# Keys and queries issued from ScalarE's queue, and a new order of the drain, in a kernel of banded attention and two MLPs

## The chip, the core and the metric

The kernel runs on one core of a Trainium2 chip, as one launch. Its time is the device time of that launch in microseconds (us). The profile comes from one further execution of the same program.

## What is computed

The reference takes q, k and v (2 batches, 8 heads, 768 positions, 64 features each), applies attention with a causal local band of `n_local` = 96 and `n_global` = 8 global columns, and sends the result through two MLPs, 512 to 2048 to 512. Everything is float32.

```
scores = scale * q @ k^T + bias            # bias: -slope[head] * distance
scores = where(keep, scores, -1e9)         # keep: is_global or (0 <= rel < n_local)
a = exp(scores - max(scores)); a = a / (sum(a) + 1e-9)
x = (a @ v) laid out as (1536 tokens, 512)
h = x @ w_in;  x = (h * sigmoid(h)) @ w_out
h = x @ w_in2; y = (h * clip(h + 3, 0, 6) / 6) @ w_out2
```

## The kernel before

**Tiles and groups.** The 16 (batch, head) pairs are taken two heads at a time, which makes 8 head pairs (`NPAIR`), each with 6 tiles of 128 queries (`NT`). That gives 48 tiles `u`, 24 pairs of tiles `r`, and 12 groups of four tiles `m` (`NM`). A tile needs only 256 key columns (its own block, the block before, and the global columns), so a tile costs two matmuls of 128x256 for the scores, a biased maximum on VectorE (`negated`, L648), two exponentials on ScalarE (`exps`, L883), up to four transposes on TensorE (`turn_probs`, L1138), a copy out of PSUM (`copy_t`, on ScalarE L894 or VectorE L668) and the matmuls with v (`values`, L1165).

**The inverses.** The rows of probabilities aren't divided by their sums. Instead the inverses of the sums of a group are transposed on TensorE (`turn_inverses`, L1149), copied to `turned` by VectorE (`copy_rows`, L662), written to a small DRAM tensor `inv_rows` (`rows_out`, L290, 8 rows of 512 bytes) and read back, repeated over 64 partitions for each head, as `inverses` (`rows_in`, L296, two DMAs). VectorE then multiplies the group's output by them (`x_scaled`, L674). In the loop over m, `x_scaled(m - 3)` stands right behind `copy_rows(m - 1)`, so a group's rows have about two turns of the loop for their way out and back. The times at which `copy_rows` ends, and those of `x_scaled`, are therefore the two ends of this trip.

**Queues.** SyncE (SP) issues nearly all DMAs in program order, and a wait in it stops all that follow. In the loop over m it runs: wait for `turned`, issue `rows_out(m)`; if `QK_AT` names m, wait for `s_done` and issue the keys and queries of head pair it (L214, L217); wait for `inv_out`, which tells that the rows are in DRAM; issue `rows_in(m)`; if `V_AT` names m, wait for `pv_done` and issue the values (L227); then a load of w_in (`WI_AT`, L232) or of w_out (`WO_AT`, L237). Keys, queries and values have two buffers each, so the load for head pair it can start once the last use of pair it - 2 is done. ScalarE issues three DMAs of queries at the very start and none after.

**The drain.** After the loop, TensorE starts step 0 of the first MLP while attention's last groups finish. The MLP uses a Strassen-Winograd form with seven products per step, in the order P1, P2, P6, P5, P7, P3, P4 (`product`, L1193), each with x as a sum of two parts, `x_hi` and `x_lo`. Product P7 reads the piece T3, and P4 reads T4. The pieces T1 to T4 are sums that GpSimd forms in `x_t`. In before, GpSimd makes `x_lo` of B11, B21, T2 and T1 (`X_WORK`) and VectorE makes those of B22, T3 and T4 (`x_low`, L618). `c_sum` (L624) adds product results on VectorE; P4 waits for `c_ok`, the count of the second `c_sum`, and for `x_lo` of T4.

**After the drain** come 32 steps of products and down projections (L1193, L1279, L1280, L1288), the first of them in part under the drain. The change touches none of these.

Of the kernel before, what the change touches and what calls it, by code (L numbers as in the profile page):

```python
# [14 lines left out]
NPAIR = NB * NH // 2  # L15
NT = S // P
# [7 lines left out]
HALF = TB // P  # L24
# [13 lines left out]
          7: (("h", 0, 1),), 8: (("l", 0, 1),), 9: (("s", 1, 0), ("s", 1, 1)), 10: (("s", 1, 2), ("s", 1, 3)),  # L38
          11: (("h", 1, 0),), 12: (("l", 1, 0),), 13: (("h", 1, 1),), 14: (("l", 1, 1),), 15: (("o", 0, 0),)}
X_WORK = {16: (("s", 0, 0), ("s", 0, 1)), 17: (("h", 0, 0), ("s", 1, 0)), 18: (("h", 1, 0), ("s", 1, 1)), 19: (("l", 0, 0),),  # L40
          20: (("l", 1, 0),), 21: (("h", 2, 0), ("h", 3, 0)), 22: (("l", 2, 0),), 23: (("l", 3, 0),)}


QK_AT = {0: 3, 2: 4, 3: 5, 5: 6, 6: 7}
V_AT = {1: 2, 2: 3, 4: 4, 5: 5, 7: 6, 8: 7}
WI_AT = {1: (1,)}
WO_AT = {3: (0,), 6: (1,)}

# [20 lines left out]
def at_least(eng, sem, value):  # L71

    if isinstance(value, int) and value <= 0:
        return
    eng.wait_ge(sem, value)


def build(nc, qT, kT, v, w_in1, w_out1, w_in2, w_out2, counts, inv_rows, out):
    outer = ExitStack()
    with outer:  # L80
# [138 lines left out]
        def load_qk(sp, it):  # L219
            load_k(sp, it)  # L220
            load_q(sp, it)
# [4 lines left out]
        def load_v(sp, it):  # L226
            sp.dma_start(v_raw[it % 2][:, :, :, :], v[it]).then_inc(v_in[it % 2], 16)  # L227
# [30 lines left out]
        @block.sync  # L258
        def _(sp):
            sp.dma_start(words[:, :], counts).then_inc(words_in, 16)  # L260
            sp.dma_start(k_raw[0][:, 0:K_FIRST], kT[0][:, 0:K_FIRST]).then_inc(k_first, 16)
            sp.dma_start(k_raw[0][:, K_FIRST:KW], kT[0][:, K_FIRST:KW]).then_inc(k_in[0], 16)

            sp.wait_ge(k_first, 16)
            load_k(sp, 1)

            def first_w():
                for s in range(2):
                    load_wi(sp, s)
                    load_wo(sp, s)  # L270

            def banded():

                sp.wait_ge(k_in[1], NQK)
                load_v(sp, 0)
                load_wi(sp, 0)

                def next_qk(it):
                    sp.wait_ge(s_done, HALF * (it - 1))
                    load_qk(sp, it)  # L280

                def next_v(it):
                    if it > 1:
                        sp.wait_ge(pv_done, HALF * (it - 1))
                    load_v(sp, it)


                def rows_out(m):
                    sp.wait_ge(turned_kept, m + 1)
                    sp.dma_start(inv_rows[m].rearrange("h (u q) -> (h u) q", q=P), turned[:, m % 2, :]).then_inc(inv_out, 16)  # L290

                def rows_in(m):
                    sp.wait_ge(inv_out, 16 * (m + 1))
                    at_least(sp, x_ok, m - 1)
                    for h in range(2):
                        sp.dma_start(inverses[D * h:D * h + D, m % 2, :],  # L296
                                     inv_rows[m, h].partition_broadcast(D)).then_inc(inv_in[m % 2], 16)

                next_qk(2)
                next_v(1)  # L300
                for m in range(NM):
                    rows_out(m)
                    if m in QK_AT:
                        next_qk(QK_AT[m])
                    rows_in(m)
                    if m in V_AT:
                        next_v(V_AT[m])
                    for s in WI_AT.get(m, ()):
                        load_wi(sp, s)
                    for s in WO_AT.get(m, ()):  # L310
                        load_wo(sp, s)

            def general():
                load_v(sp, 0)
                with sp.Fori(1, NPAIR) as it:
                    sp.wait_ge(a_pv, 2 * NT * it)
                    sp.dma_start(k_raw0[:, 0:KW], kT[it]).then_inc(k_in[0], 16)
                    sp.dma_start(q_raw0[:, :], qT[it]).then_inc(q_in[0], 16)
                    sp.dma_start(v_raw0[:, :, :, :], v[it]).then_inc(v_in[0], 16)
                first_w()  # L320
            either(sp, banded, general)

            def store(b, t):
                sp.wait_ge(y_dve if t % 2 else y_act, HALF * (2 + b) + t // 2 + 1)
                sp.dma_start(out[b, t], y_out[:, t, :]).then_inc(stored, 16)
            load_wi(sp, 2)
            for s in range(2, NSTEP):
                if s + 1 < NSTEP:
                    load_wi(sp, s + 1)
                load_wo(sp, s)  # L330
                if s == 3 * STEPS + 3:
                    for t in range(NT):
                        store(0, t)
            for i, t, cols in LAST:
                dve_before = sum(j < i for j in LAST_DVE)
                if i in LAST_DVE:
                    sp.wait_ge(y_dve, HALF * 3 + dve_before + 1)
                else:
                    sp.wait_ge(y_act, HALF * 3 + i - dve_before + 1)
                sp.dma_start(out[1, t][:, cols], y_out[:, t, cols]).then_inc(stored, 16)  # L340
            sp.wait_ge(stored, 16 * (NT + len(LAST)))
# [186 lines left out]
        def _(dve):  # L528
# [80 lines left out]
            def x_low(blk, i):  # L609

                b = blk % 2
                src = {B11: x_quad(b, 0), B21: x_quad(b, 2), B22: x_quad(b, 3), T1: x_t[:, 0, :, :], T2: x_t[:, 1, :, :],
                       T3: x_t[:, 2, :, :], T4: x_t[:, 3, :, :]}[i]
                dve.wait_ge(x_hi_ok, 7 * blk + i + 1)
                if blk == 0 and i == B22:

                    dve.wait_ge(x_lo_ok, 4)
                nc.vector.tensor_tensor(x_lo[:, i, :, :], src, x_hi[:, i, :, :], ALU.subtract).then_inc(x_lo_ok, 1)  # L618

            def c_sum(s, i, bank, add, product):  # L620
# [55 lines left out]
            def banded():  # L676
                numbers()
                base()

                def negations(r):  # L680
                    u = 2 * r
                    if u % NT == 0 and 0 < u < 4 * NT:
                        dve.wait_ge(bias_ok, 2 * (u // NT))
                    for k in (u, u + 1):
                        negated(k, 0)
                        negated(k, 1)

                negated(0, 0)
                dve.wait_ge(bias_own1, 1)
                negated(0, 1)  # L690
                band_bias()
                negated(1, 0)
                dve.wait_ge(bias_band1, 1)
                negated(1, 1)
                negations(1)
                inverse(0)
                negations(2)
                copy_t(2)
                negations(3)
                inverse(1)  # L700
                copy_t(3)
                for m in range(2, NM):
                    negations(2 * m)
                    inverse(2 * m - 2)
                    if m == 2:
                        copy_rows(0)
                        copy_t(4 * m - 3)
                    inverse(2 * m - 1)
                    if m > 2:
                        copy_t(4 * m - 3)  # L710
                    negations(2 * m + 1)
                    if m > 2:
                        copy_rows(m - 1)
                        x_scaled(m - 3)
                    copy_t(4 * m - 1)
                    if m == 2:
                        copy_rows(1)
                inverse(NR - 2)
                inverse(NR - 1)
                copy_t(NU - 3)  # L720
                x_low(0, B22)
                c_sum(0, 0, 1, p1_c, P2)
                copy_t(NU - 1)
                copy_rows(NM - 1)
                x_scaled(NM - 3)
                x_low(0, T3)
                x_scaled(NM - 2)
                x_low(0, T4)
                c_sum(0, 1, 0, p5_c, P7)
                silu(0, 0)  # L730
                c_sum(0, 2, 1, u2_c, P3)
                for n in range(1, 4):
                    silu(0, n)
                x_scaled(NM - 1)
# [132 lines left out]
        def _(act):  # L867
# [7 lines left out]

            def exps(u):

                at_least(act, pt_done, u - DEEP + 1)
                at_least(act, sum_ok, (u - DEEP) // 2 + 1)
                for h in range(2):  # L880
# [64 lines left out]
            def banded():  # L945
# [30 lines left out]
                keep(0, p1_c, 0, P1)  # L976
                copy_t(NU - 4)
                nc.scalar.activation(warm, three[:, :], ACT.Sigmoid)
                copy_t(NU - 2)
                x_high(0, T3)  # L980
                gated(0, 0)
                keep(0, u2_c, 0, P6)
                x_high(0, T4)
                keep(0, p5_c, 1, P5)
                gated(0, 1)
                gated(0, 2)
                gated(0, 3)
# [393 lines left out]
```

## Time and profile before

| what | value |
|---|---|
| median of 3 runs | 580.64 us |
| lowest and highest run | 579.97 us, 582.3 us |
| profiled execution, its own time | 580.89 us |
| its span in the trace | 578.9 us |
| TensorE busy | 570.8 us (99% of the span) |
| VectorE, ScalarE, GpSimd busy | 367.3, 328.9, 262.6 us |
| keys, queries, values of one head pair | 464.0, 384.0, 704.0 KB |
| one load of w_in or w_out | 512.0 KB |
| starts of `exps` for tiles 16, 22, 28, 34 | 25.24, 33.21, 44.69, 50.61 us |
| granted TensorE clock | 1.00 throughout (2.4 GHz) |

The profiled execution took 0.25 us more than the median. 2.0 us of its time lie outside the span. The trace gives the time of each instruction, what ended an engine's idle time before it, and a chain of work that ended last. A DMA's row is only its issue (the queue's name ends in q); when it lands is told apart.

### The profile page before, as it was taken

To read this page: it belongs to the slowest core of one execution; us is meant where nothing else is said; L and a number is where in the kernel's file an instruction comes from. 1 tells how busy PE (TensorE), PEld (TensorE's weight loads), DVE (VectorE), ACT (ScalarE), POOL (GpSimd) and SP (SyncE) were. 2 spreads that over 40 slices of the span, in tenths; PEclk is the share of its full clock that TensorE was granted. 3 is DMA by queue.
4 is the path that set the end of the run, shared out by engine and by line. 5 is a ranking of instruction groups with operands and counts; after the bars stand their busy time and mean duration, and the time that the engine had idled before them with its cause. 6 is when DMAs were issued, how large, how long until landed. Compare 5 with 4: busy or idle time off the path is not lost.

```text
span 578.9 us, 9619 instructions
## 1 busy us (share of the span) xinstructions
PE 570.8 (99%) x3438; PEld 517.3 (89%) x3438; DVE 367.3 (63%) x681; ACT 328.9 (57%) x639; POOL 262.6 (45%) x259
## 2 busy tenths in 40 slices
PE   9998999999999999999999999999999999999998
PEld 6877889999999999999999999999998999999996
DVE  7887987657545767585555677575459675555331
ACT  7978866554444775444456576455456654555441
POOL 6665856678333036294333316594331354331110
PEclk9999999999999999999999999999999999999999
DMA  7778540322222113213211213222111243211002
GB/s 254 248 246 280 169 162 12 142 72 74 75 72 74 36 37 110 72 40 107 72 50 61 72 31 116 72 67 78 58 54 37 75 172 119 61 49 37 1 1 109
DMA packets 16996, 53.25 MB, mean 92 GB/s; under 512 B 2131, under 2 KB 2739, under 8 KB 16947
## 3 DMA queue, kind: packets, MB, share of 16 engines
q1 hardware_dynamic: 16514, 51.83, 26.4%
q10 hardware_dynamic: 432, 0.79, 0.4%
q8 instruction: 28, 0.46, 0.3%
q14 instruction: 22, 0.17, 0.1%
HBM read 49.41 MB, written 3.19 MB: 91 GB/s over the span
## 4 chain that ended last, share of the span: by engine, by line
PE 86%; DMA 8%; SPq 2%; DVE 1%; ACT 1%; issue 1%; POOL 0%; DVEq 0%; POOLq 0%
PE ps L1193 40%; PE ps L1288 23%; PE ps L1279 15%; PE ps L1280 8%; DMA inv_rows<-turned 7%; SPq L296 1%; DMA inverses<-inv_rows 1%; ACT probs L883 1%; SPq L227 1%; PE ps L1165 1%; DVE negs L648 0%; DVE x_lo L618 0%; DMA words<-in_counts 0%; ACT probsT L894 0%; DVEq L250 0%
## 5 line engine op out<-in xcount | busy, mean ns | idle before, releaser
L434 POOL TENSOR_TENSOR wo_lo<-wo_raw,wo_hi 128x1024 fp32r<-128x1024 f32 x32 | 76.7, 2396 | 236.0 <-ACT wo_hi L943 235.9
L1193 PE MATMUL ps<-x_hi,wi_hi 128*128 128x384 f32 x448 | 150.4, 336 | 0.7 <-DVE x_lo L618 0.7
L1193 PE MATMUL ps<-x_lo,wi_hi 128*128 128x384 f32 x448 | 149.9, 334 | 0.0
L1193 PE MATMUL ps<-x_hi,wi_lo 128*128 128x384 f32 x448 | 149.8, 334 | 0.0
L624 DVE TENSOR_TENSOR c_sb<-ps,p_c 128x384 f32<-128x384 f32 x64 | 35.7, 557 | 152.5 <-PE ps L1193 152.4
L923 ACT ACTIVATE p_c<-ps 128x384 f32<-128x384 f32 x64 | 31.5, 492 | 121.6 <-PE ps L1193 121.6
L1193 PEld LDWEIGHTS ps<-x_hi,wi_hi 128*128 128x128 f32 x448 | 84.1, 188 | 3.0 <-issue 1.3
L1193 PEld LDWEIGHTS ps<-x_hi,wi_lo 128*128 128x128 f32 x448 | 84.1, 188 | 0.5
L1193 PEld LDWEIGHTS ps<-x_lo,wi_hi 128*128 128x128 f32 x448 | 84.1, 188 | 0.0
L1028 ACT ACTIVATE g_hi<-g_f 128x768 fp32r<-128x768 f32 x64 | 50.6, 839 | 46.2 <-DVE g_f L634 25.4
L1288 PE MATMUL ps<-wo_hi,g_lo 128*128 128x512 f32 (+1 forms) x194 | 75.3, 388 | 0.0
L1288 PE MATMUL ps<-wo_lo,g_hi 128*128 128x512 f32 (+1 forms) x194 | 75.3, 388 | 0.0
L606 DVE TENSOR_TENSOR wi_lo<-wi_raw,wi_hi 128x896 fp32r<-128x896 f32 x60 | 75.2, 1291 | 0.0
L1288 PE MATMUL ps<-wo_hi,g_hi 128*128 128x512 f32 (+1 forms) x194 | 75.0, 387 | 0.0
L901 ACT ACTIVATE wi_hi<-wi_raw 128x896 fp32r<-128x896 f32 x60 | 53.6, 938 | 0.0
L1279 PE MATMUL ps<-g_hi,wo_lo 128*128 128x512 f32 x128 | 50.0, 391 | 0.0
L1279 PE MATMUL ps<-g_lo,wo_hi 128*128 128x512 f32 x128 | 50.0, 391 | 0.0
L1279 PE MATMUL ps<-g_hi,wo_hi 128*128 128x512 f32 x128 | 50.0, 391 | 0.0
L883 ACT ACTIVATE probs<-negs,negmax 128x256 f32<-128x256 f32 (+1 forms) x96 | 45.8, 481 | 6.5 <-DVE negmax L648 6.5
L1288 PEld LDWEIGHTS ps<-wo_hi,g_lo 128*128 128x128 f32 x194 | 36.4, 188 | 7.5
L1288 PEld LDWEIGHTS ps<-wo_lo,g_hi 128*128 128x128 f32 x194 | 36.4, 188 | 7.2
L1288 PEld LDWEIGHTS ps<-wo_hi,g_hi 128*128 128x128 f32 x194 | 36.4, 188 | 7.1
(112 smaller groups left out, 1041.3 us busy)
## 6 DMA issues: line engine op xcount, KB each, us to landing
wi_raw<-in_w_in SPq DMA_DIRECT2D x32, 512.0 KB, 3.4
wo_raw<-in_w_out SPq DMA_DIRECT2D x32, 512.0 KB, 3.5
v_raw<-in_v SPq DMA_DIRECT2D x8, 704.0 KB, 5.4
k_raw<-in_kT SPq DMA_DIRECT2D x7, 464.0 KB, 5.7
inverses<-inv_rows SPq DMA_DIRECT2D x24, 128.0 KB, 3.0
out_y<-y_out SPq DMA_DIRECT2D x11, 256.0 KB, 5.7
q_raw<-in_qT SPq DMA_DIRECT2D x6, 384.0 KB, 6.6
q_raw<-in_qT ACTq DMA_DIRECT2D x1, 384.0 KB, 3.8
```

Of the source, the lines that this page charges most:

```text
L227: sp.dma_start(v_raw[it % 2][:, :, :, :], v[it]).then_inc(v_in[it % 2], 16)
L434: nc.gpsimd.tensor_tensor(wo_lo[:, s % 2, :], wo_raw[:, s % 2, :], wo_hi[:, s % 2, :], ALU.subtract).then_inc(wo_lo_ok, 1)
L606: nc.vector.tensor_tensor(wi_lo[:, s % 2, at], wi_raw[:, s % 2, QC + 7 * P * part:QC + 7 * P * part + 7 * P], wi_hi[:, s % 2, at], ALU.sub ...
L624: nc.vector.tensor_tensor(c_sb[:, i, :], p_bank(bank), add[:, :], ALU.add).then_inc(c_ok, 1)
L883: nc.scalar.activation(probs[:, u % DEEP, h, a:256], negs[:, u % 3, h, a:256], ACT.Exp, bias=negmax[:, u % DEEP, h:h + 1], scale=-1.0, acc ...
L901: nc.scalar.activation(wi_hi[:, s % 2, at], wi_raw[:, s % 2, QC + 7 * P * part:QC + 7 * P * part + 7 * P], ACT.Copy).then_inc(wi_hi_ok, 1)
L923: nc.scalar.activation(dst[:, :], p_bank(bank), ACT.Copy).then_inc(kept, 1)
L1028: nc.scalar.activation(g_hi[:, s % 2, f, :], g_f[:, f, :, :].rearrange("p a t -> p (a t)"), ACT.Copy, scale=1.0 if s < NSTEP // 2 else 1.0 ...
L1193: mm = nc.tensor.matmul(p_bank(bank), w[:, s % 2, at], x[:, b, k, :], start=fresh and k == 0 and i == 0, stop=k == 1 and i == 2, skip_grou ...
L1279: nc.tensor.matmul(y_bank(i), wo[:, s % 2, w], g[:, s % 2, c, 0:512], start=first, stop=last)
L1280: mm = nc.tensor.matmul(y_bank(4 + i // 2)[:, 256 * (i % 2):256 * (i % 2) + 256], wo[:, s % 2, w], g[:, s % 2, c, 512:S], start=first and ...
L1288: mm = nc.tensor.matmul(y_bank(t)[:, cols], g[:, s % 2, c, P * t:P * t + P], wo[:, s % 2, DM * c + cols.start:DM * c + cols.stop], start=s ...
```

## The change

Six edits, in their order in the code:

1. GpSimd no longer makes `x_lo` of T1 (`X_WORK` loses entry 23); VectorE makes it, first thing after the last `inverse`.
2. `QK_AT` and `next_qk` go. The loads of keys and queries for head pairs 2 to 7 are issued by ScalarE inside `exps(u)`, ahead of the exponentials of the fifth tile (`u % NT == NT - 2`) of pair it - 2, behind the same wait on `s_done`.
3. On SyncE `rows_in(m)` therefore stands right behind `rows_out(m)`, with the wait for `inv_out` between them. The first `next_v` takes over the wait for `s_done` that `next_qk(2)` had.
4. The load of the second w_out moves from m = 6 to m = 9 (`WO_AT`).
5. On VectorE `x_low` of T3 goes ahead of `copy_rows(11)` and `x_scaled(9)`.
6. On ScalarE in the drain, `x_high` of T3 goes ahead of the last `copy_t`, and the first `gated` goes behind `keep` of P5.

```diff
-          20: (("l", 1, 0),), 21: (("h", 2, 0), ("h", 3, 0)), 22: (("l", 2, 0),), 23: (("l", 3, 0),)}
+          20: (("l", 1, 0),), 21: (("h", 2, 0), ("h", 3, 0)), 22: (("l", 2, 0),)}
-QK_AT = {0: 3, 2: 4, 3: 5, 5: 6, 6: 7}
-WO_AT = {3: (0,), 6: (1,)}
+WO_AT = {3: (0,), 9: (1,)}
...
-                def next_qk(it):
-                    sp.wait_ge(s_done, HALF * (it - 1))
-                    load_qk(sp, it)
                 def next_v(it):
                     if it > 1:
                         sp.wait_ge(pv_done, HALF * (it - 1))
+                    else:
+                        sp.wait_ge(s_done, HALF)
                     load_v(sp, it)
...
-                next_qk(2)
                 next_v(1)
                 for m in range(NM):
                     rows_out(m)
-                    if m in QK_AT:
-                        next_qk(QK_AT[m])
                     rows_in(m)
...
-                if blk == 0 and i == B22:
-                    dve.wait_ge(x_lo_ok, 4)
+                if blk == 0 and i == T1:
+                    dve.wait_ge(x_lo_ok, 3)
...
                 inverse(NR - 2)
                 inverse(NR - 1)
+                x_low(0, T1)
                 copy_t(NU - 3)
                 x_low(0, B22)
                 c_sum(0, 0, 1, p1_c, P2)
                 copy_t(NU - 1)
+                x_low(0, T3)
                 copy_rows(NM - 1)
                 x_scaled(NM - 3)
-                x_low(0, T3)
                 x_scaled(NM - 2)
                 x_low(0, T4)
...
             def exps(u):
+                it = u // NT + 2
+                if u % NT == NT - 2 and it < NPAIR:
+                    act.wait_ge(s_done, HALF * (it - 1))
+                    load_qk(act, it)
...
                 nc.scalar.activation(warm, three[:, :], ACT.Sigmoid)
+                x_high(0, T3)
                 copy_t(NU - 2)
-                x_high(0, T3)
-                gated(0, 0)
                 keep(0, u2_c, 0, P6)
                 x_high(0, T4)
                 keep(0, p5_c, 1, P5)
+                gated(0, 0)
```

On SyncE, in the loop at m = 2 and m = 3, the program before has the rows out, keys, queries, rows in, and the values:

```order
L232 DMA wi_raw<-in_w_in1 128x1024
L290 DMA inv_rows<-turned 8x128
L214 DMA k_raw0<-in_kT 128x928
L217 DMA q_raw0<-in_qT 128x768
L296 DMA inverses<-inv_rows 64x512 x2
L227 DMA v_raw1<-in_v 128x1408
L290 DMA inv_rows<-turned 8x128
L214 DMA k_raw1<-in_kT 128x928
L217 DMA q_raw1<-in_qT 128x768
L296 DMA inverses<-inv_rows 64x512 x2
L237 DMA wo_raw<-in_w_out1 128x1024
```

After the change the same stretch is

```order
L231 DMA wi_raw<-in_w_in1 128x1024
L288 DMA inv_rows<-turned 8x128
L294 DMA inverses<-inv_rows 64x512 x2
L226 DMA v_raw1<-in_v 128x1408
L288 DMA inv_rows<-turned 8x128
L294 DMA inverses<-inv_rows 64x512 x2
L236 DMA wo_raw<-in_w_out1 128x1024
```

Keys and queries are gone from this queue; the values and the weights still stand between one group's rows and the next.

On ScalarE, at tiles 3 to 10, the loads for head pairs 2 and 3 now stand between exponentials (L884; the numbers of lines are those of the changed kernel):

```order
L884 ACTIVATE probs,sums<-negs,negmax 128x256 x2
L213 DMA k_raw0<-in_kT 128x928
L216 DMA q_raw0<-in_qT 128x768
L884 ACTIVATE probs,sums<-negs,negmax 128x256 x4
L884 ACTIVATE probs,sums<-negs,negmax 128x128 x2
L884 ACTIVATE probs,sums<-negs,negmax 128x256 x2
L895 ACTIVATE probsT<-ps 128x512
L884 ACTIVATE probs,sums<-negs,negmax 128x256 x4
L213 DMA k_raw1<-in_kT 128x928
L216 DMA q_raw1<-in_qT 128x768
L884 ACTIVATE probs,sums<-negs,negmax 128x256 x2
```

Before, the same engine ran the exponentials and copies with no DMA between them.

On VectorE, in the drain, before:

```order
L656 RECIPROCAL rinv<-sums 128x2x2 x2
L668 COPY probsT<-ps 128x512
L618 TENSOR_TENSOR x_lo<-x_raw,x_hi 128x768
L624 TENSOR_TENSOR c_sb<-ps,p_c 128x384
L668 COPY probsT<-ps 128x512
L662 COPY turned<-ps 8x128
L674 TENSOR_TENSOR x_raw<-ps,inverses 128x512
L618 TENSOR_TENSOR x_lo<-x_t,x_hi 128x768
L674 TENSOR_TENSOR x_raw<-ps,inverses 128x512
L618 TENSOR_TENSOR x_lo<-x_t,x_hi 128x768
L624 TENSOR_TENSOR c_sb<-ps,p_c 128x384
```

and after:

```order
L651 RECIPROCAL rinv<-sums 128x2x2 x2
L613 TENSOR_TENSOR x_lo<-x_t,x_hi 128x768
L663 COPY probsT<-ps 128x512
L613 TENSOR_TENSOR x_lo<-x_raw,x_hi 128x768
L619 TENSOR_TENSOR c_sb<-ps,p_c 128x384
L663 COPY probsT<-ps 128x512
L613 TENSOR_TENSOR x_lo<-x_t,x_hi 128x768
L657 COPY turned<-ps 8x128
L669 TENSOR_TENSOR x_raw<-ps,inverses 128x512 x2
L613 TENSOR_TENSOR x_lo<-x_t,x_hi 128x768
L619 TENSOR_TENSOR c_sb<-ps,p_c 128x384
```

T1 has come in at the top and T3 has moved above `copy_rows` and both `x_scaled`; T4 and the second `c_sum` still stand behind both.

## Rows read from the trace of the kernel before

**Rows 1.** The page: busy us (share of the span) and instructions of each engine.

```profile
PE 570.8 (99%) x3438; PEld 517.3 (89%) x3438; DVE 367.3 (63%) x681; ACT 328.9 (57%) x639; POOL 262.6 (45%) x259
```

**Rows 2.** Timeline, TensorE: start, duration, operation [idle before <- what ended it].

```profile
39.99 1.79 PE L1114 MATMUL ps<-k_raw,q_raw 64*128 64x256 f32 x16
...
46.18 1.06 PE L1138 MATMUL ps<-ident,probs 128*128 128x128 f32 x8 [0.84 <-ACT probsT L894]
47.17 2.00 PE L1114 MATMUL ps<-k_raw,q_raw 64*128 64x256 f32 x16
...
52.66 1.79 PE L1114 MATMUL ps<-k_raw,q_raw 64*128 64x128 f32 x16
...
56.05 0.63 PE L1138 MATMUL ps<-ident,probs 128*128 128x128 f32 x4 [1.01 <-DVE probsT L668]
...
60.14 1.79 PE L1114 MATMUL ps<-k_raw,q_raw 64*128 64x256 f32 x16 [0.71 <-DVE turned L662]
```

**Rows 3.** Who waited for whom, whole span: us in total, times, longest.

```profile
DVE x_raw L674 <- DMA inverses<-inv_rows: 4.6, 4, 2.1
```

**Rows 4.** The last-ending chain in order of time: start, us, what.

```profile
25.04 5.87 DMA inv_rows<-turned
...
32.68 4.64 DMA inv_rows<-turned
...
50.45 4.17 DMA inv_rows<-turned
...
56.40 4.13 DMA inv_rows<-turned
...
62.31 5.00 DMA inv_rows<-turned
```

**Rows 5.** Timeline, SyncE's queue: start and duration of each issue.

```profile
24.56 0.43 SPq L232 DMA_DIRECT2D wi_raw<-in_w_in  x1
...
38.47 1.39 SPq L237 DMA_DIRECT2D wo_raw<-in_w_out  x1
39.90 0.33 SPq L290 DMA_DIRECT2D inv_rows<-turned  x1
42.68 1.09 SPq L296 DMA_DIRECT2D inverses<-inv_rows  x2
...
74.40 0.47 SPq L290 DMA_DIRECT2D inv_rows<-turned  x1
76.63 1.08 SPq L296 DMA_DIRECT2D inverses<-inv_rows  x2
```

**Rows 6.** Timeline of the drain: two rows of TensorE, two of VectorE.

```profile
79.92 0.41 PE L1193 MATMUL ps<-x_hi,wi_hi 128*128 128x384 f32 x1 [0.72 <-DVE x_lo L618]
...
82.25 0.44 PE L1193 MATMUL ps<-x_hi,wi_hi 128*128 128x384 f32 x1
...
80.17 0.69 DVE L674 TENSOR_TENSOR x_raw<-ps,inverses 128x512 f32<-128x512 f32 x1 [0.40 <-DMA inverses<-inv_rows]
...
81.65 0.55 DVE L624 TENSOR_TENSOR c_sb<-ps,p_c 128x384 f32<-128x384 f32 x1
```

**Rows 7.** Timeline of ScalarE and its queue, and one row of VectorE.

```profile
3.02 0.33 ACTq L217 DMA_DIRECT2D q_raw<-in_qT  x1
...
11.13 0.50 ACT L883 ACTIVATE probs<-negs,negmax 128x256 f32<-128x256 f32 x1
...
43.72 1.06 ACT L943 ACTIVATE wo_hi<-wo_raw 128x1024 fp32r<-128x1024 f32 x1 [2.48 <-DMA wo_raw<-in_w_out]
...
12.24 0.42 DVE L648 CUSTOM_DVE_ANT_0 negs<-ps,m_bias 128x256 f32<-128x256 f32 x1
```

**Rows 8.** DMA queues from 2 to 6 us, then 10 to 16: packets, MB, share of 16 engines.

```profile
q10 hardware_dynamic: 399, 0.74, 56.0%
q1 hardware_dynamic: 308, 0.55, 42.9%
...
q1 hardware_dynamic: 624, 2.38, 99.7%
```

## The prediction, made before the changed kernel had run

> **What bounds the kernel now.** I read the page first. TensorE is busy 99% of the span [rows 1], so only its idle time can be won, and the waits show none of it between the drain and the last output. What the change touches is the first 84 us. There I went to TensorE's timeline and compared equal points of the loop. A turn (one group of four tiles) without a wait takes 52.66 - 47.17 = 5.49 us. Two turns are longer: 47.17 - 39.99 = 7.18 and 60.14 - 52.66 = 7.48 [rows 2]. Together they lose 14.66 - 2 x 5.49 = 3.68 us. The waits inside them end on a VectorE copy, a ScalarE copy and `turned`. In the drain TensorE waits another 0.72 us, for `x_lo` of T3 [rows 6]. So **4.4 us is all that this stage can give back**, and 576.5 us is the floor.
>
> The third view says why VectorE and ScalarE are late. VectorE's `x_scaled` waited 4.6 us in total for `inverses`, up to 2.1 at a time [rows 3], and ScalarE's split of the first w_out waited 2.48 us for its load [rows 7]. Both loads come from SyncE's queue. The chain of waits shows what keeps this queue late: the trip of `inv_rows`, issue to landing, in nearly every turn (5.87, 4.64, 4.17, 4.13, 5.00 us) [rows 4]. SyncE can do nothing during the trip, and then needs 1.1 us for the two `rows_in` and 0.6 for the load behind them. The trip is 76.63 - 74.40 = 2.2 us with nothing ahead of it [rows 5], and 4.1 to 4.2 right behind a load of values or weights. 4.15 + 1.1 + 0.6 + 0.1 = 5.95 us per turn, longer than TensorE's 5.49. From m = 2 (issued at 25.04) to m = 10 (74.40) SyncE needs 49.4 us for 8 turns. So **SyncE's round of waits is the second bound**, and it reaches the end: product P4 starts at 82.25, right behind the second `c_sum` (81.65), which VectorE's order puts behind `x_scaled(10)` (80.17, waiting for `inverses`) [rows 6]. P4 starts 82.25 - 76.63 = 5.6 us after `rows_in(10)` is issued.
>
> **The change, part by part.**
>
> *Keys and queries leave SyncE.* Their two issues (0.8 us) stood inside the trip of `inv_rows`, where SyncE waits anyway. Taking them out shortens no turn by itself. They also stood behind `rows_out`, not ahead of it, so that trip doesn't get shorter either. What they did stand ahead of is `rows_in` and the values. That cost VectorE's wait of 2.1 us at m = 5, and most of it goes.
>
> *They come on another queue, at about the same times.* `exps(16)`, `(22)`, `(28)` and `(34)` ran near 25, 33, 45 and 51 us, where SyncE issued the same loads before. Now they can run beside the values and weights that `inv_rows` must queue behind. No row shows that in the loop, but the start does: from 2 to 6 us two queues were filled, and q10 took 56% and q1 43% of the engines' time, while q1 alone took 99.7% from 10 to 16 us [rows 8]. Two queues share; neither waits for the other to finish. At 2.38 MB in 6 us (0.40 MB/us) keys are 1.2 us and queries 1.0 us of all engines. A load of values (0.72 MB, 1.8 us) that meets the keys grows by up to 1.2 us, and `inv_rows` behind it. I place them: keys 4 at about 25.9, when w_in (24.56, [rows 5]) is still in its queue, +1.2; keys 5 at 33.8 against values issued at 33.3, +0.9; keys 6 and 7 less surely, +0.3 each. Sum **+2.7 us** on SyncE's round. The bounds are 0 (they miss each other) and 4.6 (four times 1.15).
>
> The Trainium skill, "DMA: Bandwidth & Descriptors", section "Issuing engines are not separate DMA queues", says that DMAs of different issuing engines run on the same 16 engines and interleave, and its rules for authors add that spreading them saves only issue time. The start of this trace agrees (56% and 43%). By that rule all four loads would collide in full and the sum below would be about 1.9 us higher; by a reading in which the small write is not slowed it would be 2.7 us lower.
>
> *ScalarE issues them.* Six pairs of issues, 0.33 us and more each [rows 7], 0.75 us a pair. The one row of a DMA issue on ScalarE's queue lies beside a short activation, so part may be hidden; bounds 0.3 and 0.8. Most pairs fall where ScalarE has room. The first does not: `exps(4)` starts at 11.13 with no wait before it, and VectorE's tile 7 (12.24, [rows 7]) needs it before the next scores. This moves the front of attention by 0.6 us (0 to 0.8). SyncE's round, which starts at 25.04 behind loads of its own, hides it; without that cover it would cost the 0.6.
>
> *The second w_out moves from m = 6 to m = 9.* At m = 6 its issue goes (-0.6), and the next trip has no load ahead: 4.13 becomes about 3.0, with `inverses` still ahead (-1.1). At m = 9 it stands ahead of the trip of m = 10: +0.6 for the issue, and 2.2 becomes 4.15 (+1.9). Net **+0.8**. That last trip is the one the drain waits for.
>
> *Smaller terms of the round.* At m = 3 the trip was 4.64, with late `inverses` ahead of the values; 4.15 now: -0.5. The load of w_out took 1.39 us to issue [rows 5]; at 0.5 it saves 0.9, but `rows_out(4)` then stands closer behind it (its trip was 42.68 - 39.90 = 2.8, then 3.7): 0. At m = 8 the trip of 5.00 stood 0.8 over its like with no cause that I find: -0.8.
>
> *The drain.* T3 ahead of `copy_rows` and T1 off GpSimd take away the wait of 0.72 us before P7. That is worth nothing while P4 waits for `x_scaled(10)`, which stays ahead of T4 and the second `c_sum`. If the rows are back early, it is worth the 0.72. Moving `gated` and `x_high` on ScalarE is hidden under VectorE's order: 0.
>
> **Sum.** SyncE's round: +2.7 + 0.8 - 0.5 - 0.8 = **+2.2 us** at the start of P4, and everything behind it follows without slack. The stalls at 42 to 60 us may shrink or shift, but the end is set by the round. 580.89 + 2.2 = 583.1 for a profiled execution; this one lay 0.25 above the median, so **582.8 us**.
>
> **Rivals.**
>
> *A. The rows come back sooner.* If the small write is hardly slowed, the terms without collisions give -0.5 us only. But SyncE's lateness feeds itself: a trip starts right behind the load of values because SyncE is late. If it catches up once, the trip starts a few tenths of a microsecond or more after that load, falls to 3 us or less, and a turn of 4.9 us fits under 5.49. Then the two long turns and the drain's wait go: -4.4 + 0.6 for ScalarE's issues = -3.8, 577.1; half of it gives 579. For it: the inverses no longer queue behind keys and queries. Against: `inv_rows(2)` still goes out behind values and w_in, 5.87 us, where the lateness began.
>
> *B. It changes little.* Collisions of 1 us or less are paid back by the move of w_out out of m = 6. 580 to 581.5. This is also the case in which the change does not do what it says: the inverses are issued behind their rows, but at the same time as before.
>
> *C. Slower than the forecast.* All four loads collide in full (+1.9), and values that share the engines with keys arrive after `values` wants them, which stalls TensorE itself. 585 to 586. It decides from collisions of about 1 us each; the forecast is its mild form, slower too.
>
> **How the numbers follow.** Forecast (581.5 to 584) 0.40; A 0.25 (of which 0.14 below 577.7); B 0.20; C 0.15. The range reaches from the better half of A to C: **577.7 to 585.7**. A measurement of this kernel can tell about 0.5% (2.9 us) from no change, which is 577.7 and 583.5. Faster 0.15, from A. Slower 0.29: C and a third of the forecast. Same 0.56.
>
> **What would show it.** SyncE's issues of `inv_rows` at m = 3 and m = 10 (32.68 and 74.40 before): forecast 33.9 and about 75; A before 32 and before 71. The trip of m = 2: over 6.5 us if queues share as at the start, 5.9 or less if not. The last one: above 4 us behind w_out. VectorE's wait for `inverses` before the loop's `x_scaled`: still near 3 to 4 us in total, but gone from m = 5. ScalarE's `exps(4)` at 11.9. TensorE's wait before P7 gone and one before P4 in its place, P4 near 84.5. The forecast is wrong if small writes pass the bulk of another queue freely, if ScalarE hides its issues, or if SyncE stops being late before m = 6.

## The result, and the profile after

| | before | changed kernel |
|---|---|---|
| median | 580.31 us (4 runs) | 588.27 us (4 runs) |
| lowest and highest | 579.62, 582.3 us | 583.42, 589.84 us |
| profiled execution | 580.89 us | 588.38 us |

The ratio is 1.0109, with a 95% interval of 1.0057 to 1.016; here and below it is an estimate from the fast runs and not the quotient of the two medians (1.0137). The change makes the kernel 1.1% slower. The forecast of 582.8 us had the sign of the sum right and its size wrong: 588.3 lies above the range (577.7 to 585.7).

The profiled execution took 7.5 us more than that of before. The page answers to [rows 1]:

```profile
PE 571.4 (97%) x3438; PEld 518.0 (88%) x3438; DVE 368.1 (63%) x682; ACT 329.0 (56%) x639; POOL 261.0 (45%) x258
```

Every engine does the same work as before; TensorE's share fell because it waits. The view of who waited for whom (first 100 us) says for what; its columns are total us, times and longest. The first row answers to [rows 3]:

```profile
DVE x_raw L669 <- DMA inverses<-inv_rows: 11.9, 6, 4.6
...
PE ps L1139 <- DVE probsT L663: 6.0, 3, 3.4
```

VectorE waits 11.9 us for the inverses where it waited 4.6, up to 4.6 at a time. That longest wait is for m = 2:

```profile
38.96 0.69 DVE L669 TENSOR_TENSOR x_raw<-ps,inverses 128x512 f32<-128x512 f32 x1 [4.55 <-DMA inverses<-inv_rows]
```

Its inverses were issued at 31.88, beside keys 5 on the other queue, and were there 7.1 us later; in before it was at most 3.9 (30.92 to 34.84). What it is late with is `probsT`, and TensorE waits for that. TensorE's timeline shows it (start, us, operation, idle before and what ended it), against [rows 2, 6]:

```profile
40.40 0.63 PE L1139 MATMUL ps<-ident,probs 128*128 128x128 f32 x4 [3.43 <-DVE probsT L663]
...
47.00 0.63 PE L1139 MATMUL ps<-ident,probs 128*128 128x128 f32 x4 [1.05 <-DVE probsT L663]
...
54.67 1.75 PE L1166 MATMUL ps<-probsT,v_raw 128*64 128x128 f32 x28 [1.12 <-DMA v_raw<-in_v]
...
61.07 0.63 PE L1139 MATMUL ps<-ident,probs 128*128 128x128 f32 x4 [1.48 <-DVE probsT L663]
...
88.25 0.44 PE L1194 MATMUL ps<-x_hi,wi_hi 128*128 128x384 f32 x1 [1.80 <-DVE c_sb L619]
...
89.49 3.43 PE L1166 MATMUL ps<-probsT,v_raw 128*64 128x128 f32 x32
```

P4 starts at 88.25 instead of 82.25: 6.0 of the 7.5 us are there by then. The chain that ended last names the trips of `inv_rows` again, as in [rows 4] but longer:

```profile
24.84 7.02 DMA inv_rows<-turned
...
33.64 7.01 DMA inv_rows<-turned
...
42.43 3.19 DMA inv_rows<-turned
...
56.79 5.45 DMA inv_rows<-turned
63.39 2.25 DMA inv_rows<-turned
...
79.62 3.09 DMA inv_rows<-turned
```

Turn by turn (issue of `rows_out(m)` to that of `rows_out(m + 1)`, and for m = 10 the trip itself), beside what the prediction's terms gave (its -0.6 and +0.6 for issuing w_out stand in m = 6 and 9, and the shorter issue at m = 3 and the longer trip at m = 4, which it set off against each other, stand apart as -0.9 and +0.9):

| m | before, us | after, us | difference | forecast |
|---|---|---|---|---|
| 2 | 7.64 | 8.80 | +1.16 | +1.2 |
| 3 | 7.22 | 8.79 | +1.57 | -0.5 |
| 4 | 4.55 | 4.98 | +0.43 | +0.9 |
| 5 | 6.00 | 9.38 | +3.38 | +0.3 |
| 6 | 5.95 | 6.60 | +0.65 | -0.3 |
| 7 | 5.91 | 4.03 | -1.88 | -1.1 |
| 8 | 6.78 | 6.29 | -0.49 | -0.8 |
| 9 | 5.31 | 5.91 | +0.60 | +0.6 |
| 10 | 2.23 | 3.09 | +0.86 | +1.9 |
| sum | | | +6.28 | +2.2 |

Less 0.2 us of an earlier start and 0.1 behind `rows_in(10)`, 6.28 is the 6.0 us of P4. Two turns carry the miss, m = 3 and above all m = 5. The trips alone, without the issues of the weights in the same turns, grew by 1.15 us at m = 2, 2.37 at m = 3, 3.37 at m = 5 and 1.28 at m = 6, together 8.2. The move of w_out (its issue in m = 6 and 9, the trips of m = 7 and 10) gave 1.0 us back.

The other 1.45 us come right behind P4's wait. There 32 matmuls of `values` take 3.43 us (last row above). Before it was

```profile
83.50 1.97 PE L1165 MATMUL ps<-probsT,v_raw 128*64 128x128 f32 x32
```

The windows show why. Columns: stretch, its us, busy us and instructions of PE, PEld, DVE, ACT and POOL, granted clock, DMA share, GB/s.

```profile
86.00:89.80 3.80, 2.00 (x15) 1.43 (x15) 3.51 (x7) 1.17 (x3) 0.00 (x0) 1.00 0.46 141
89.80:93.20 3.40, 3.40 (x33) 3.07 (x28) 1.18 (x3) 1.87 (x3) 1.37 (x3) 0.50 1.01 361
```

TensorE was busy for 2.00 of 3.80 us, and then was granted 0.50, which is 1.2 GHz, for 3.4 us. In before the clock was 1.00 throughout. 6.0 + 1.45 = 7.5, the whole difference.

**Why the trips grew.** ScalarE and its queue, then SyncE's queue, around m = 2 to 5 (start, us, issue; compare [rows 5, 7]):

```profile
24.77 0.34 ACTq L213 DMA_DIRECT2D k_raw<-in_kT  x1
...
31.82 0.57 ACT L895 ACTIVATE probsT<-ps 128x512 f32<-128x512 f32 x1
...
31.91 0.36 ACTq L213 DMA_DIRECT2D k_raw<-in_kT  x1
...
46.69 1.06 ACT L944 ACTIVATE wo_hi<-wo_raw 128x1024 fp32r<-128x1024 f32 x1 [1.33 <-DMA wo_raw<-in_w_out]
46.70 0.35 ACTq L213 DMA_DIRECT2D k_raw<-in_kT  x1
```

```profile
31.88 1.09 SPq L294 DMA_DIRECT2D inverses<-inv_rows  x2
33.01 0.58 SPq L226 DMA_DIRECT2D v_raw<-in_v  x1
33.64 0.33 SPq L288 DMA_DIRECT2D inv_rows<-turned  x1
...
46.77 0.59 SPq L226 DMA_DIRECT2D v_raw<-in_v  x1
47.41 0.33 SPq L288 DMA_DIRECT2D inv_rows<-turned  x1
55.02 1.09 SPq L294 DMA_DIRECT2D inverses<-inv_rows  x2
```

Keys 5 were issued at 31.91, while ScalarE was in an activation (31.82 to 32.39). In the program they stand right ahead of `exps(22)`, which started at 33.30. The DMA was handed out 1.4 us ahead of the engine's own work there. Its wait for `s_done` doesn't set the time alone (the scores that it counts were done at 31.1): the waits of the instructions ahead of it in ScalarE's program hold it too, as keys 6 show. So keys 5 come 1.1 us **ahead** of the values (33.01) and 1.7 us ahead of `inv_rows(3)`, where before it stood behind both. Keys 6 (46.70) were issued together with the values (46.77): they stood behind ScalarE's split of the first w_out, whose load was itself late (issued at 41.80 instead of 38.47) and ended the wait at 46.69. Which queue (q10 ScalarE's, q1 SyncE's) moved what, as packets, MB and share of 16 engines, in four stretches: 25 to 29, 29 to 32, 33 to 37 and 49 to 52 us.

```profile
q1 hardware_dynamic: 270, 1.11, 90.7%
q10 hardware_dynamic: 6, 0.02, 1.5%
```
```profile
q10 hardware_dynamic: 259, 0.79, 65.9%
q1 hardware_dynamic: 80, 0.20, 17.2%
```
```profile
q10 hardware_dynamic: 267, 0.82, 71.2%
q1 hardware_dynamic: 128, 0.24, 19.5%
```
```profile
q1 hardware_dynamic: 122, 0.62, 51.3%
q10 hardware_dynamic: 153, 0.49, 45.9%
```

At m = 2 the values and w_in, issued first (23.73, 24.37), were moved first, and keys and queries 4 after them; `inv_rows(2)` landed at 31.86, with both. At m = 3 keys and queries 5 went first, and the values behind. At m = 5 both were issued together and shared. In all three the small write came out behind 0.87 MB (2.2 us at 0.40 MB/us) more of loads, or nearly so, than its own queue held. At m = 5 that isn't all: from 53 to 54 us the engines' share was 0.26, with values and `inv_rows(5)` both still under way (the values ended TensorE's wait at 54.67, the rows landed at 55.0). No run here shows what they waited for. The Trainium skill, "DMA: Bandwidth & Descriptors", section "Queues, rings and completion order", says that each DMA engine takes turns between the queues that have work, a packet at a time. The rows of 49 to 52 us agree (51.3% and 45.9%). Those of 25 to 29 don't show it (90.7% and 1.5%, with keys 4 issued at 24.77), and there the measurement stands; whether ScalarE's queue had work ready in that stretch no view tells.

### The profile page after: what moved, and what is told of

Read it like the earlier page. It is cut to its first block, busy times and chain, and to the rows that moved or that the text cites. A ratio compares the mean times of both kernels' runs of the same rounds, so it can differ in the third digit from the quotient of the medians.

```text
span 586.4 us, 9619 instructions
## 1 busy us (share of the span) xinstructions
PE 571.4 (97%) x3438; PEld 518.0 (88%) x3438; DVE 368.1 (63%) x682; ACT 329.0 (56%) x639; POOL 261.0 (45%) x258
## 4 chain that ended last, share of the span: by engine, by line
PE 85%; DMA 9%; SPq 2%; DVE 1%; ACT 1%; issue 1%; POOL 0%; DVEq 0%; ACTq 0%; POOLq 0%
PE ps L1194 39%; PE ps L1289 22%; PE ps L1280 15%; PE ps L1281 8%; DMA inv_rows<-turned 7%; SPq L294 2%; DMA v_raw<-in_v 1%; PE ps L1166 1%; ACT probs L884 1%; DMA inverses<-inv_rows 0%; SPq L226 0%; DVE negs L643 0%; SPq L236 0%; DMA words<-in_counts 0%; DVE x_lo L613 0%
## 5 line engine op out<-in xcount | busy, mean ns | idle before, releaser
L884 ACT ACTIVATE probs<-negs,negmax 128x256 f32<-128x256 f32 (+1 forms) x96 | 45.9, 482 | 12.3 <-DVE negmax L643 11.3
```

Of the source, the lines that this page charges most:

```text
L884: nc.scalar.activation(probs[:, u % DEEP, h, a:256], negs[:, u % 3, h, a:256], ACT.Exp, bias=negmax[:, u % DEEP, h:h + 1], scale=-1.0, acc ...
```

## The experiments

The theory after the result (T): the cost is the 0.87 MB of keys and queries that come ahead of the small write, at whose return SyncE waits. Rivals: the issues on a second queue cost it themselves (R1); the move of w_out or the new drain does (R2); and, for the mechanism, that it is the second queue and not what lies ahead (R3). Each median stands beside the one of before that was measured with it.

### Halves of the change

One half alone, keys and queries on ScalarE, with SyncE's order otherwise as before:

```diff
-                    if m in QK_AT:
-                        next_qk(QK_AT[m])
...
+                it = u // NT + 2
+                if u % NT == NT - 2 and it < NPAIR:
+                    act.wait_ge(s_done, HALF * (it - 1))
+                    load_qk(act, it)
```

> The kernel before, with one edit of the change alone: keys and queries of head pairs 2 to 7 are issued by ScalarE; w_out stays at m = 6 and the drain keeps its old order. Theory V (volume ahead): ScalarE issues 0.87 MB, about 2.2 us of all DMA engines, just before SyncE's late values, so it goes ahead of the rows' write; the trips of m = 2, 3 and 5 are about 7 us, as in the changed kernel, and the time is 584 to 588, most of the loss. Rival W (w_out at m = 9 and the new drain make the loss): within 1 us of the kernel before, 580 to 581.

Measured: 584.98 us against 580.85, ratio 1.0062 (1.0044 to 1.0079). Its profiled execution was its slowest run, 589.03 us. Two of its trips and one of its waits:

```profile
33.83 6.52 DMA inv_rows<-turned
...
47.77 6.71 DMA inv_rows<-turned
```

```profile
62.53 1.09 PE L1136 MATMUL ps<-ident,probs 128*128 128x128 f32 x4 [3.27 <-DVE probsT L662]
```

The trips of m = 3 and 5 above are long again, and from SyncE's issues those of m = 2 and 6 were too (32.06 - 24.93 = 7.13 and 63.42 - 56.50 = 6.92 us). The other half, with keys and queries left on SyncE (edits 1, 4, 5 and 6):

> The changed kernel with keys and queries back on SyncE's queue at their old places: what is left is w_out at m = 9 and the drain's new order. Theory V: the trips are 4.1 to 5.9 us again; w_out ahead of the trip of m = 10 costs up to 0.9 and its absence at m = 6 gives 1.7 back, so 579.5 to 581. Rival W: 584 or more.

Measured: 582.55 us against 580.85, ratio 1.0015 (0.9988 to 1.0041). The median lies above the 579.5 to 581 that I had expected, the ratio not clear of before. The halves sum to 0.8%, within the interval of the whole (0.6 to 1.6%). **Most of the loss is the move of the loads.**

The parts of the second half, w_out at m = 9 alone (`WO_AT = {3: (0,), 9: (1,)}`), the drain alone (edits 1, 5, 6), and the changed kernel with w_out back at m = 6:

> The kernel before, with the second w_out at m = 9 instead of m = 6 and nothing else. By the prediction's term +0.8 us: 580.5 to 582. The measured times of the second experiment leave room for 0 to 1.5.

> The kernel before, with the drain's new order on VectorE, ScalarE and GpSimd and nothing else. By the prediction 0, as P4 waits for x_scaled(10) in either order: 580 to 581.5. If T3's wait (0.72 us) counts, 579.5 to 580.5.

> The changed kernel with the second w_out back at m = 6. The prediction priced this move at +0.8 us (gives 1.7 at m = 6 and 7, costs 2.5 at m = 9 and 10). With the long trips of the changed kernel still there: 583.5 to 588, within 1.5 us of the changed kernel on either side. If w_out ahead of the last trip makes part of the loss, 2 us or more under the changed kernel.

Measured: 582.49 us (ratio 1.0024, 0.9997 to 1.0051), 581.18 us (1.0006, 0.998 to 1.0032) and 585.62 us (1.0071, 1.0048 to 1.0095), before at 581.18. The first lies a little above its expectation. The drain costs nothing that can be measured. The term of +0.8 us (0.14%) for w_out lies inside its interval. Taking it back leaves 0.7%, so R2 falls as the main cause. Whether w_out costs more in the changed kernel than alone (1.0109 against 1.0071) stays open: the two intervals overlap.

### The issues without their bytes

Before, with two loads of 4 KB on ScalarE where the change has its pairs, and the real ones still on SyncE (VectorE waits for them once, ahead of the last `x_scaled`):

```diff
+                it = u // NT + 2
+                if u % NT == NT - 2 and it < NPAIR:
+                    act.wait_ge(s_done, HALF * (it - 1))
+                    at_least(act, extra_in, 32 * (it - 2))
+                    for n in range(2):
+                        act.dma_start(x_raw[:, 7, 752 + 8 * n:760 + 8 * n], qT[it][:, 8 * n:8 * n + 8]).then_inc(extra_in, 16)
```

> The kernel before, with twelve more DMAs issued by ScalarE at the changed kernel's places, of 128 rows of 32 bytes each (4 KB); keys and queries stay on SyncE. It prices ScalarE's issues and waits without their volume. Rival I (ScalarE's issues make the loss): 583 or more, with ScalarE's exponentials late by 0.7 us per pair. Theory V: at most 0.6 us, 580 to 581.2.

Measured: 582.49 us against 580.85, ratio 1.0039 (1.0019 to 1.0059). By the ratio that is 2.3 us, more than the 0.6 at most that I had expected. ScalarE's issues lie beside activations here too. Three of SyncE's pairs were long, here with the last issues of ScalarE's queue below them:

```profile
49.73 2.25 SPq L296 DMA_DIRECT2D inverses<-inv_rows  x2
...
62.77 1.94 SPq L296 DMA_DIRECT2D inverses<-inv_rows  x2
...
75.38 2.22 SPq L296 DMA_DIRECT2D inverses<-inv_rows  x2
...
50.37 0.34 ACTq L884 DMA_DIRECT2D x_raw<-in_qT  x1
50.74 1.24 ACTq L884 DMA_DIRECT2D x_raw<-in_qT  x1
```

A pair of `rows_in` mostly takes 1.09 us, so these three add 3.1 us to the round. Only at the first were both queues issuing, and there ScalarE's second issue was long too. The other two came over 10 us after ScalarE's last issue. The pair at 43.05, beside two issues of ScalarE at 43.55, took 1.09; and with the drain alone, where ScalarE issues nothing in the loop, a pair took 1.89 us at 74.48. The Trainium skill, "Perfetto Trace Analysis", section "DMA Instruction — HWDGE (DVE, Sync)", has a lock on a shared descriptor generator inside the time of an issue. The rows at 50 us would fit that, the others don't need it. What makes an issue long, and so where the 0.39% arises, these runs leave open. In the changed kernel it hardly shows, since its `rows_in` take 1.08 or 1.09 us in all turns from m = 2 on. That twelve added DMAs cost something is measured; that R1 makes the loss of the change is not borne out, as the next run shows.

The reverse, the changed kernel with all its issues and 8 columns of each load (attention then works on old keys and queries, so that part of the computation is left out):

```diff
-                    load_qk(act, it)
+                    act.dma_start(k_raw[it % 2][:, 0:8], kT[it][:, 0:8]).then_inc(k_in[it % 2], 16)
+                    act.dma_start(q_raw[it % 2][:, 0:8], qT[it][:, 0:8]).then_inc(q_in[it % 2], 16)
```

> The changed kernel, with ScalarE's loads of keys and queries for head pairs 2 to 7 cut to their first 8 columns (4 KB each instead of 464 and 384), so that issues, waits and order stay and the volume goes; attention is then computed with old keys and queries. Theory V (the volume ahead of the rows' write makes the loss): the trips of m = 3 and 5 fall from 7.0 and 7.6 us to 4.2 or less, and the time to 578 to 581. If only the issues and waits on ScalarE counted, it would stay at 585 or more.

Measured: 579.13 us against 581.27, ratio 0.9971 (0.9938 to 1.0004), by the ratios 1.4% or 8 us under the changed kernel. SyncE's queue in it:

```profile
23.23 0.30 SPq L288 DMA_DIRECT2D inv_rows<-turned  x1
28.19 1.09 SPq L294 DMA_DIRECT2D inverses<-inv_rows  x2
...
29.96 0.33 SPq L288 DMA_DIRECT2D inv_rows<-turned  x1
34.24 1.09 SPq L294 DMA_DIRECT2D inverses<-inv_rows  x2
```

The trips of m = 2 and 3 are 4.96 and 4.28 us instead of 7.02 and 7.01. **The loss is in the bytes, not in the issues.** This run also removes bytes that before has, so it says nothing on what the change could have gained.

### Second queue or order

Before, one queue only, with keys and queries ahead of the small write:

```diff
-                    rows_out(m)
                     if m in QK_AT:
                         next_qk(QK_AT[m])
+                    rows_out(m)
```

> The kernel before, with each load of keys and queries issued on SyncE just ahead of rows_out(m) instead of just behind it: one queue, no work for ScalarE, only the order of the volume is the changed kernel's. Theory V, in the form that the place in the order of arrival counts and not the second queue: the trips of m = 0, 2, 3, 5 and 6 rise by about 2.2 us, VectorE waits for inverses by 8 us or more in total, 583 to 588. Rival Q (it takes a second queue): the trips rise by 1 us or less and the time stays within 1.5 us of the kernel before.

Measured: 589.18 us against 581.27, ratio 1.0136 (1.0098 to 1.0174), not faster than the changed kernel and a little above the 583 to 588 expected. Two trips of its chain, m = 2 and 3:

```profile
28.15 7.09 DMA inv_rows<-turned
37.97 5.27 DMA inv_rows<-turned
```

R3 falls as a condition: no second queue is needed for a loss of this size, only loads ahead of a write that is waited for. But it is made up otherwise. The trips of m = 0, 2, 3, 5 and 6 grew by 3.3, 1.2, 0.6, 1.2 and 1.1 us, only the first by the 2.2 or more that I had expected. And this order also puts the two issues themselves ahead of each of these writes, 37.97 - 37.02 = 0.95 us a time, which the changed kernel doesn't pay. So the order of the bytes is one part of the changed kernel's longer trips. From the issue of the inverses ahead of it to the landing of `inv_rows(3)` pass 37.97 + 5.27 - 35.25 = 7.99 us here. In the changed kernel it is 33.64 + 7.01 - 31.88 = 8.77 us, and for m = 5 it is 55.02 - 45.64 = 9.38, with the same loads (inverses 0.26, values 0.72, keys and queries 0.87 MB). The 0.8 to 1.4 us more came with two queues, and these runs don't explain it.

### The wait itself

If SyncE's wait is the bound, then taking it off the path must bring the loss back wherever the loads are. `rows_in(m - 1)` now stands behind `rows_out(m)`, when its rows have been in DRAM for long; only the last two groups keep the old order. `inv_out` becomes two semaphores, by parity of m:

```diff
                     rows_out(m)
-                    rows_in(m)
+                    if 0 < m < NM - 1:
+                        rows_in(m - 1)
+                    if m >= NM - 2:
+                        rows_in(m)
```

In before, then in the changed kernel, then in the second half alone, and in the last with w_out back at m = 6:

> The kernel before, with rows_in(m - 1) issued behind rows_out(m) instead of rows_in(m), except for the last two groups, so that SyncE doesn't stand still during the trip. It tells whether SyncE's round of waits is the bound, as the prediction said. If so, SyncE issues each rows_out as soon as the rows are there, the two long turns at 40 and 53 us shrink to 5.5, and the time is 576.5 to 578.5. If the bound is the volume of the DMAs or VectorE, the stalls stay: 580 to 581.

> The changed kernel, with rows_in(m - 1) issued behind rows_out(m), except for the last two groups (as in the fourth experiment). If the changed kernel loses only because SyncE stands still during longer trips, this takes the loss away: 577.5 to 580, with each rows_out issued within 0.5 us of its rows. If ScalarE's issues also cost by themselves, it stays 1 to 2 us above the fourth experiment's 577.8. If the volume delays the inverses' landing too, VectorE still waits at m = 3 and 5: above 581.

> The second experiment's kernel (w_out at m = 9, new drain, keys and queries on SyncE) with rows_in(m - 1) behind rows_out(m), except for the last two groups. It asks what the drain's order is worth once the round of waits is gone, as the prediction said (0.72 us if the rows are back early). Expected 576.5 to 577.5, 0.3 to 1 us under the fourth experiment; if w_out ahead of the last long trip decides, the same or up to 1 us above it.

> The eighth experiment's kernel (rows_in a turn later, new drain) with the second w_out at m = 6. With SyncE on time and no trip waited for in the loop, w_out's place should not matter except ahead of the last two trips: 576.3 to 577.3, the same as the eighth experiment's 576.8 or up to 0.5 us less.

| kernel | median, us | ratio to before |
|---|---|---|
| before, rows in later | 577.79 | 0.995 (0.9932 to 0.9969) |
| changed kernel, rows in later | 577.02 | 0.9922 (0.9891 to 0.9953) |
| second half, rows in later | 576.84 | 0.9927 (0.9902 to 0.9953) |
| the same, w_out at m = 6 | 577.08 | 0.9922 (0.9898 to 0.9947) |

The changed kernel with that one edit is 11 us faster than without, and under the 577.5 to 580 that I had expected. Its wait for the inverses, and SyncE's queue:

```profile
DVE x_raw L672 <- DMA inverses<-inv_rows: 0.9, 2, 0.7
```

```profile
28.72 0.30 SPq L288 DMA_DIRECT2D inv_rows<-turned  x1
29.12 1.09 SPq L294 DMA_DIRECT2D inverses<-inv_rows  x2
...
34.52 0.30 SPq L288 DMA_DIRECT2D inv_rows<-turned  x1
34.91 1.09 SPq L294 DMA_DIRECT2D inverses<-inv_rows  x2
```

`inv_rows(3)` goes out at 28.72 instead of 33.64. SyncE then waits for TensorE's pace (turns of 5.3 to 5.8 us), not for its own DMAs, and the loads on ScalarE's queue do no harm that can be measured. These four lie within 1 us of each other and near the floor of 576.5 us that the prediction had worked out. Where keys and queries are issued no longer matters. The new drain may: the three kernels that have it are 0.7 to 0.95 us under the one that hasn't. Its first wait in the drain was 0.71 us for `x_lo` of T3, ahead of P7, and theirs 0.19, ahead of P4. That is what the prediction had priced at 0.72 if the rows are back early, but the intervals overlap, so it is likely and not shown. All four beat both kernels; the lowest median is 576.84 us.

## Why the prediction was wrong

**The bound: right.** SyncE's round of waits reached the end. P4's own wait on `c_sb` appeared (1.80 us), the one before P7 went, and P4 moved by just what the rounds lost. The last four runs show it from the other side.

**"Two queues share": the term was mis-sized, and the forecast fell by it.** It stood in the sum at +2.7 us for four collisions, with 4.6 as its bound; the four trips grew by 8.2. For m = 2 it held: +1.2 forecast, +1.16 measured, trip 7.02 (over 6.5, as the sharing case asked). For keys 5, 6 and 7 it had +0.9, +0.3 and +0.3, and the trips grew by 2.37, 3.37 and 1.28. Three steps failed in it:

- It let only the keys (1.2 us) count against the values. Values of 0.72 MB that share with 0.87 MB of keys and queries lose up to 1.8 us, and all of 2.2 when these come first. The prediction had both numbers and used the first.
- It placed keys 5 at 33.8 us, behind the values, at the time of the first exponential. The queue ran ahead of ScalarE's work, and keys 5 came at 31.91, ahead of the values and beside the inverses of m = 2.
- It gave keys 6 only +0.3, at their old time of 45 us. The first two long turns made the load of the first w_out late, keys 6 had to wait behind its split on ScalarE, and SyncE was late by as much, so that keys 6 and values 5 were issued at 46.70 and 46.77. That one turn grew by 3.4 us. A term that depends on when two streams meet must be followed through the turns that it lengthens.

The trip of m = 5 lasted even longer than these volumes make it, which the runs leave open. The signs that the prediction named fit this: `inv_rows(3)` went out at 33.64 (33.9 forecast) but `inv_rows(10)` at 79.62 (about 75), and VectorE's waits for inverses came to 11.9 us (3 to 4), 2.69 of them at m = 5, where they were to be gone.

**ScalarE's issues: wrong in mechanism, harmless in the sum.** `exps(4)` was forecast at 11.9 us; it started at 10.94 (11.13 before), with both issues beside the activations ahead of it. The issues cost ScalarE nothing that this trace shows, and the sum had counted nothing for them. That twelve added DMAs cost 0.39% was not foreseen, and its cause is open.

**w_out: mis-sized too, and of the other sign in this trace.** Forecast +0.8, measured -1.0. The two issues were as forecast (-0.6 and +0.6). The trip of m = 7 fell by 1.88 and not 1.1, and the last one rose by 0.86 and not 1.9: behind w_out it took 3.09 us, not 4.15. The row behind the forecast (4.13 at m = 7 of before) also had w_out and the inverses ahead, but the engines were full when it was issued (98% from 55 to 56 us); here they had been nearly idle (1.4% from 78 to 79 us). Which sign holds stays open: moved alone, w_out measured 1.0024 (0.9997 to 1.0051), which fits the forecast better than this trace. The smaller term of m = 8 gave -0.49 for -0.8. **The drain: right**, 0 forecast and 1.0006 measured.

**TensorE's clock: not foreseen.** No row of before has it below 1.00, and the prediction didn't ask what a wait of TensorE does to the matmuls behind it. It cost 1.45 us in the profiled execution, whose mean clock was 0.997. The other runs of the changed kernel had 0.991 to 0.994, so most of them had more of it.

Rival C, slower than the forecast with values that come late, was the nearest: TensorE did wait 1.12 us for `v_raw`. It was given 0.15 and a price of at most 586, from the same mis-sized collision. Rival A asked for short trips, which needed the opposite of what the second queue did.

## What to carry to other kernels

When a queue waits for its own small write, look at everything issued ahead of that write, on every queue: here loads of either queue lengthened the wait. Moving bulk loads to another engine's queue takes them out of the program's order and can put them ahead. First ask whether the wait need be there: reading back a turn later gave 0.5% in before and about 2% in the changed kernel (577.02 against 588.27 us). And a DMA put among an engine's instructions is issued when its own semaphores and the waits ahead of it in that program allow, here 1.4 us before the exponential that it was put in front of.

## What the runs showed of the hardware

- **The time of an issue isn't constant.** The same pair of issues took 1.09 us in most turns and 1.89 to 2.25 in a few, with another queue issuing beside it and without. Twelve added loads of 4 KB cost 0.39%.
- **Bulk on another queue delays a small write and its read back.** A write of 4 KB that took 4.64 us took 7.01 with 0.87 MB issued ahead of it on the other queue, and 4.28 when those loads were cut to 4 KB each.
- **A stretch at half clock can follow a wait of TensorE.** In the run of keys and queries alone:

```profile
36.00:40.60 4.60, 0.96 (x10) 0.59 (x6) 1.57 (x5) 0.00 (x0) 0.79 (x1) 1.00 0.73 229
40.60:44.10 3.50, 3.50 (x30) 3.17 (x31) 2.92 (x17) 3.33 (x13) 0.96 (x2) 0.51 0.34 103
```

TensorE was busy 0.96 of 4.60 us and then had 0.51 for 3.5 us. A second one, about twice as long, lay around its wait of 3.27 us (0.50 from 62.5 to 66.9 us). With keys and queries ahead on one queue there were two (0.91 on average from 40 to 60 us and again from 60 to 80). In the four kernels with the later rows the mean clock was 1.00 in every run. Yet the changed kernel kept 1.00 behind its own wait of 3.43 us at 40.40, with TensorE busy 0.97 of the 4.40 us before, and lost it behind 1.80 us at 88.25: neither the length of one wait nor that busy time decides it. In some kernels the clock sorts the runs: with w_out at m = 9 alone, five runs at 1.00 took 580.1 to 581.6 us and five at 0.994 or 0.997 took 583.4 to 585.4. It doesn't explain why the runs of the changed kernel spread over 583 to 590 us: the fastest had 0.994, and one of 588.4 us had 0.997.
